# Attention's first units with constants, small loads and work in another order, and other counts of unit products in the routing stage

## The diff under test

Constants are made in another order: first `last1` and `linit`, after which VectorE may begin (`SCANNED`), then the rest; `ew` and `u_d` are no longer cleared, since the host pads them. `u` is loaded at once in one load, and the gate's weights in one padded load of 128 x 420 floats, as soon as the first decays are there; ScalarE instead of VectorE copies the identity into `ew`. VectorE makes `leading(0, 0)`, `decays(0, 1)` and `u_sum` before `keys(0, 0)`, and GpSimd scales unit 0 before it multiplies unit 1. TensorE makes 10 unit products before the first transposes and 7 after the first diagonal. In the routing stage 19 unit products stand where 8 were, one is put between the quarters of TAB0, and the later counts change from 4 to 3 and 5 to 6. ScalarE reads the number of tiles earlier.

```diff
--- before.py
+++ after.py
@@ -41,9 +41,10 @@
 RL = WL + 3 * PAIRS * P + H * HP2
 EW = 2 * D + GW
 FIRST = 2 * SB
-FILLED = 8 + 2 + 1 + 4
-SHAPED = FILLED + 4
-CONSTS = SHAPED + 4
+CLEARED = 3
+SCANNED = CLEARED + 1
+FILLED = SCANNED + 3 + 2 + 1 + 4
+CONSTS = FILLED + 3
 HEADS = (0, 2, 4, 6, 1, 3, 5, 7)
 LEAD = 6
 
@@ -238,7 +239,9 @@
 
 
         consts = sem("consts")
-        small_in = sem("small_in")
+        u_in_s = sem("u_in_s")
+        ew_in = sem("ew_in")
+        ew_done = sem("ew_done")
         u_sum_done = sem("u_sum_done")
         w_in = [sem(f"w_in{i}") for i in range(SLOTS)]
         raw_in = [sem(f"raw_in{i}") for i in range(SLOTS)]
@@ -432,7 +435,11 @@
         def _(pool):
             for x in (rp_done, rk_done):
                 pool.sem_inc(x, LEAD)
-            for t in (last1, ident[:], linit[0], linit[1], ew, u_d, before[:], zrow[:]):
+            for t in (last1, linit[0], linit[1]):
+                nc.gpsimd.memset(t, 0.0).then_inc(consts, 1)
+            pool.wait_ge(consts, CLEARED)
+            nc.gpsimd.memset(last1[:, :, P:Q], 1.0).then_inc(consts, 1)
+            for t in (ident[:], before[:], zrow[:]):
                 nc.gpsimd.memset(t, 0.0).then_inc(consts, 1)
             for t in (ones[:], tri[:]):
                 nc.gpsimd.memset(t, 1.0).then_inc(consts, 1)
@@ -442,17 +449,12 @@
                 nc.gpsimd.iota(t[:], pattern, base=base, channel_multiplier=down,
                                allow_small_or_imprecise_dtypes=True).then_inc(consts, 1)
             pool.wait_ge(consts, FILLED)
-            nc.gpsimd.memset(last1[:, :, P:Q], 1.0).then_inc(consts, 1)
             nc.gpsimd.affine_select(out=ident[:], in_=ident[:], compare_op=ALU.not_equal, fill=1.0,
                                     base=0, pattern=[[-1, P]], channel_multiplier=1).then_inc(consts, 1)
             nc.gpsimd.affine_select(out=tri[:], in_=tri[:], compare_op=ALU.is_gt, fill=0.0,
                                     base=0, pattern=[[1, P]], channel_multiplier=-1).then_inc(consts, 1)
             nc.gpsimd.affine_select(out=before[:], in_=before[:], compare_op=ALU.is_gt, fill=-1.0,
                                     base=0, pattern=[[1, P]], channel_multiplier=-1).then_inc(consts, 1)
-
-            pool.wait_ge(consts, CONSTS)
-            pool.dma_start(xa[N:N + 1, :], zrow[:]).then_inc(sc_out, 16)
-            pool.dma_start(gate_by_token[N:N + 1, :], zrow[:, 0:1]).then_inc(gate_zero, 16)
 
             def products(b, c, i):
                 s = c % SLOTS
@@ -486,11 +488,14 @@
                     scaled(*after(*after(b, c)))
 
             whole(0, 0)
+            scaled(0, 0)
             whole(0, 1)
-            scaled(0, 0)
+            scaled(0, 1)
             whole(0, 2)
-            scaled(0, 1)
             whole(0, 3)
+            pool.wait_ge(consts, CONSTS)
+            pool.dma_start(xa[N:N + 1, :], zrow[:]).then_inc(sc_out, 16)
+            pool.dma_start(gate_by_token[N:N + 1, :], zrow[:, 0:1]).then_inc(gate_zero, 16)
             over_units(pool, step)
 
 
@@ -564,15 +569,7 @@
                       yT_done, w1l_done, w2l_done, xgl_done, hl_done, yg_done, wml_done, xlo_done, g6_done,
                       glo_done, ov_done):
                 dve.sem_inc(x, LEAD)
-            dve.wait_ge(consts, SHAPED)
-            for q in range(2):
-                half = slice(HP2 * q, HP2 * q + HP2)
-                for x in range(2):
-                    cols = slice(GW * x + D * q, GW * x + D * q + D)
-                    nc.vector.tensor_copy(ew.rearrange("p (a x) e -> p x a e", x=2)[half, x, :, cols],
-                                          ident[half, HP2 * q:HP2 * q + D].rearrange("p (o e) -> p o e", o=1)
-                                          .to_broadcast([HP2, 2, D])).then_inc(consts, 1)
-            dve.wait_ge(consts, CONSTS)
+            dve.wait_ge(consts, SCANNED)
 
             def flat(ap):
                 return ap.rearrange("p a t -> p (a t)")
@@ -638,14 +635,15 @@
                     leading(*after(*after(b, c)))
 
             decays(0, 0)
-            keys(0, 0)
             leading(0, 0)
             decays(0, 1)
+            dve.wait_ge(u_in_s, 16)
+            nc.vector.tensor_copy(u_sum, u_d.rearrange("p (a o) -> p a o", o=1).to_broadcast([P, PAIRS, HP2])).then_inc(u_sum_done, 1)
+            keys(0, 0)
+            leading(0, 1)
             keys(0, 1)
-            leading(0, 1)
-            dve.wait_ge(small_in, 96)
-            nc.vector.tensor_copy(u_sum, u_d.rearrange("p (a o) -> p a o", o=1).to_broadcast([P, PAIRS, HP2])).then_inc(u_sum_done, 1)
             diagonal(0, 0)
+            dve.wait_ge(consts, CONSTS)
             decays(0, 2)
             over_units(dve, step)
 
@@ -810,12 +808,18 @@
             for x in x_out:
                 act.sem_inc(x, 32)
             act.sem_inc(o_out, 16)
+            act.dma_start(u_d, u_in[:, :]).then_inc(u_in_s, 16)
+            act.wait_ge(w_in[0], 16)
+            act.dma_start(ew, wg_in[:, :, :]).then_inc(ew_in, 16)
             act.wait_ge(consts, CONSTS)
+            act.wait_ge(ew_in, 16)
             for q in range(2):
-                act.dma_start(u_d[HP2 * q:HP2 * q + D], u_in[q]).then_inc(small_in, 16)
-                for x, cols in ((0, slice(2 * D, EW)), (1, slice(0, GW))):
-                    act.dma_start(ew.rearrange("p (a x) e -> p x a e", x=2)[HP2 * q:HP2 * q + D, x, :, cols],
-                                  wg_in[q, x]).then_inc(small_in, 16)
+                half = slice(HP2 * q, HP2 * q + HP2)
+                for x in range(2):
+                    cols = slice(GW * x + D * q, GW * x + D * q + D)
+                    nc.scalar.copy(ew.rearrange("p (a x) e -> p x a e", x=2)[half, x, :, cols],
+                                   ident[half, HP2 * q:HP2 * q + D].rearrange("p (o e) -> p o e", o=1)
+                                   .to_broadcast([HP2, 2, D])).then_inc(ew_done, 1)
 
             def copy_k(b, c):
                 if c < CH - 1:
@@ -853,13 +857,11 @@
             over_units(act, step)
             act.wait_ge(dif_done, 1)
             nc.scalar.activation(ex, dif, ACT.Exp).then_inc(ex_done, 1)
+            tiles = tiles_used(act)
             act.wait_ge(gateT_done, 1)
             nc.scalar.copy(gate_T[0:UNITS, :], GATE).then_inc(gate_sb_done, 1)
             act.wait_ge(gate_sb_done, 1)
             act.dma_start(gate_by_token[0:N, :].rearrange("(i p) o -> i (p o)", p=P), gate_T[0:UNITS, :]).then_inc(gate_out, 16)
-
-
-            tiles = tiles_used(act)
 
             def x_part(t):
                 ready(act, gx_done, t)
@@ -941,6 +943,8 @@
                       fp_done, yf_done):
                 pe.sem_inc(x, LEAD)
             pe.wait_ge(consts, CONSTS)
+            for i in range(10):
+                pe.matmul(XP[:, 0:P], ident[:], ident[:], start=True, stop=True)
 
             def transpose_k(b, c):
                 ready(pe, kd_done, b * CH + c)
@@ -1029,8 +1033,10 @@
             transpose_k(0, 0)
             scores(0, 0)
             pe.wait_ge(u_sum_done, 1)
-            pe.wait_ge(small_in, 96)
             diagonal(0, 0)
+            for i in range(7):
+                pe.matmul(XP[:, 0:P], ident[:], ident[:], start=True, stop=True)
+            pe.wait_ge(ew_done, 4)
             over_units(pe, step)
 
 
@@ -1043,23 +1049,25 @@
             pe.matmul(COUNT, ones[:], cumt[:, :, UNITS - 1], start=True, stop=True).then_inc(count_done, 1)
             pe.matmul(RANK, ones[:], cumt.rearrange("p e i -> p (e i)"), start=True, stop=False)
             pe.matmul(RANK, before[:], oneh.rearrange("p e i -> p (e i)"), start=False, stop=True).then_inc(rank_done, 1)
-            fill(8)
-
-            def table(dst, v):
+            fill(19)
+
+            def table(dst, v, between):
                 for i in range(UNITS):
                     if i % CH == 0:
+                        if i:
+                            fill(between)
                         pe.wait_ge(pos_done, i // CH + 1)
                     ins = pe.matmul(dst, pos_oh[:, i, :], v[:, i, :], start=(i == 0), stop=(i == UNITS - 1))
                 return ins
 
             pe.wait_ge(first_done, 1)
-            table(TAB0, val_first).then_inc(tab0_done, 1)
+            table(TAB0, val_first, 1).then_inc(tab0_done, 1)
             pe.wait_ge(gate_done, 1)
             pe.transpose(GATE, gate, ident[:]).then_inc(gateT_done, 1)
             fill(8)
             pe.wait_ge(vals_done, 1)
-            table(TAB, vals).then_inc(tab_done, 1)
-            fill(4)
+            table(TAB, vals, 0).then_inc(tab_done, 1)
+            fill(3)
 
 
             tiles = tiles_used(pe)
@@ -1079,7 +1087,7 @@
                 return pe.matmul(dst, a_lo, b_hi, start=False, stop=last)
 
             transpose_g(0)
-            fill(5)
+            fill(6)
             pe.wait_ge(gate_sb_done, 1)
             pe.wait_ge(tables, 1)
             with pe.Fori(0, tiles) as t:
@@ -1181,11 +1189,13 @@
```

(6 more changed lines are left out.)

## The computation

```python
for t in range(S):                                  # S = 768, D = 48
    cur = einsum('bhd,bhe->bhde', u[None] * kt, vt)
    y[:, :, t] = einsum('bhd,bhde->bhe', rt, state + cur)
    state = wt[:, :, :, None] * state + einsum('bhd,bhe->bhde', kt, vt)
# x = y by tokens: 3072 x 384
do = (x @ w_skip) > 0
e = argmax(x[do] @ w_gate, axis=1)                  # 8 experts, gate = the expert's softmax share
x[do] += gate * (relu(x[do] @ w1[e]) @ w2[e])       # 384 -> 1024 -> 384
h = x @ w_in                                        # 384 -> 2048
out = (h * clip(h + 3, 0, 6) / 6) @ w_out           # 2048 -> 384
```

## Baseline

| what | value |
| --- | --- |
| time, median of three runs (lowest to highest) | 752.32 us (751.54 to 753.69) |
| profiled execution: its own time, its span | 753.17 us, 751.4 us |
| PE busy | 700.8 us (93%) |
| DVE, ACT, POOL busy | 415.7, 287.6, 145.0 us |
| chain that ended last, by engine | PE 80%, DVE 9%, issue 4%, DMA 2%, POOL 2% |
| chain's line `DMA attention<-wg_in_dram` | 1% |
| granted TensorE clock in 40 slices of the span | 9 (tenths) in all but the tenth (5), the 20th (8) and the 21st (7) |

### Its profile

How to read it: one execution, slowest core, us unless ns; L and a number is a source line. 1 busy time by engine, 2 the same in 40 slices (tenths; PEclk the granted TensorE clock), 3 DMA queues, 4 the chain that set the end, 5 groups by cost and what they waited for, 6 DMA issues and landing times.

```text
span 751.4 us, 13851 instructions
## 1 busy us (share of the span) xinstructions
PE 700.8 (93%) x4999; PEld 605.4 (81%) x4999; DVE 415.7 (55%) x590; ACT 287.6 (38%) x523; POOL 145.0 (19%) x190
## 2 busy tenths in 40 slices
PE   1899898979999999947999999999999999999997
PEld 1777777769999999946888888888888888888885
DVE  5899999974666767644654433433343343334332
ACT  0234242412555555533543333433243333334332
POOL 8344444212444444440000000000000000000000
PEclk9999999995999999987999999999999999999999
DMA  8788887126565555533430200200020010001001
GB/s 339 259 285 306 305 296 274 65 79 260 186 225 210 201 215 211 203 100 123 114 118 1 84 0 0 84 0 0 0 84 0 0 55 29 0 0 43 0 1 42
DMA packets 27789, 90.10 MB, mean 120 GB/s; under 512 B 4306, under 2 KB 13582, under 8 KB 22516
## 3 DMA queue, kind: packets, MB, share of 16 engines
q1 hardware_dynamic: 17232, 74.03, 27.9%
q10 hardware_dynamic: 7524, 9.47, 3.6%
q0 software_dynamic: 3008, 6.28, 2.5%
HBM read 73.26 MB, written 17.32 MB: 121 GB/s over the span
## 4 chain that ended last, share of the span: by engine, by line
PE 80%; DVE 9%; issue 4%; DMA 2%; POOL 2%; ACT 1%; ACTq 1%; POOLq 0%; DVEq 0%; SPq 0%
PE psum L1077 23%; PE psum L1079 23%; PE psum L1078 23%; PE psum L1013 3%; DVE attention L584 2%; DVE attention L603 2%; DVE attention L620 1%; PE psum L1052 1%; PE psum L1115 1%; DVE attention L611 1%; DMA attention<-wg_in_dram 1%; PE psum L962 1%; PE psum L972 1%; PE psum L1025 1%; PE psum L1073 1%
## 5 line engine op out<-in xcount | busy, mean ns | idle before, releaser
L785 DVE SCALAR_TENSOR_TENSOR last<-last,psum 128x512 f32<-128x512 f32 x96 | 66.0, 687 | 158.0 <-ACT last L915 158.0
L915 ACT ACTIVATE last<-psum,three 128x512 f32<-128x512 f32 x96 | 66.2, 689 | 155.5 <-PE psum L1079 155.5
L1077 PE MATMUL psum<-xT_hi,wm_hi 128*128 128x512 f32 x288 | 113.2, 393 | 1.6 <-DVE xT_lo L770 1.6
L1078 PE MATMUL psum<-xT_lo,wm_hi 128*128 128x512 f32 x288 | 112.7, 391 | 0.0
L1079 PE MATMUL psum<-xT_hi,wm_lo 128*128 128x512 f32 x288 | 112.5, 391 | 0.0
L1077 PE MATMUL psum<-g_hi,wm_hi 128*128 128x512 f32 x288 | 112.5, 391 | 0.0
L1079 PE MATMUL psum<-g_hi,wm_lo 128*128 128x512 f32 x288 | 112.2, 389 | 0.0
L1078 PE MATMUL psum<-g_lo,wm_hi 128*128 128x512 f32 x288 | 112.0, 389 | 0.0
L789 DVE TENSOR_TENSOR g_lo<-last,g_hi 128x512 fp32r<-128x512 f32 x96 | 66.5, 693 | 67.3 <-ACT g_hi L918 67.3
L918 ACT CAST g_hi<-last 128x512 fp32r<-128x512 f32 x96 | 59.7, 622 | 74.6 <-DVE last L785 74.6
L1077 PEld LDWEIGHTS psum<-xT_hi,wm_hi 128*128 128x128 f32 x288 | 54.4, 189 | 14.1 <-issue 2.9
(11 more groups left out here) (137 smaller groups left out, 1131.4 us busy)
## 6 DMA issues: line engine op xcount, KB each, us to landing
experts<-w_in_dram SPq DMA_DIRECT2D x17, 1536.0 KB, 6.7
attention<-wrkv_dram SPq DMA_DIRECT2D x24, 1024.0 KB, 7.1
attention<-wrkv_dram SPq DMA_DIRECT2D x24, 260.0 KB, 4.1
last<-wm_in_dram SPq DMA_DIRECT2D x16, 384.0 KB, 3.2
xa_dram<-attention ACTq DMA_DIRECT2D x24, 192.0 KB, 2.6
xb_dram<-attention ACTq DMA_DIRECT2D x24, 192.0 KB, 3.4
last<-xb_dram SPq DMA_DIRECT2D x6, 768.0 KB, 5.3
out_dram<-last SPq DMA_DIRECT2D x6, 768.0 KB, 3.8
```

What stands on the lines that cost most here:

```text
L785: nc.vector.scalar_tensor_tensor(out=g6[i], in0=rel[i], scalar=6.0, in1=FP[i], op0=ALU.min, op1=ALU.mult).then_inc(g6_done, 1)
L915: nc.scalar.activation(rel[i], FP[i], ACT.Relu, bias=three[:, 0:1]).then_inc(rel_done, 1)
L1077: pe.matmul(dst, a_hi, b_hi, start=first, stop=False)
L1078: pe.matmul(dst, a_hi, b_lo, start=False, stop=False)
```

## Forecast, written ahead of the run

TensorE, 80% of the chain behind both stretches, was taken as the bound, so savings should reach the end: 752.3 - 4 (start) - 5 (routing) = 743.3, with a little lost in later attention units 743.8 us, range 740.8 to 748.0.

## On the chip

Change in run time: -1.2%.

The changed kernel takes 743.9 us (741.7 to 745.08, four runs) against 752.74 us of the kernel before, run beside it: a ratio of 0.988 with a 95% interval of 0.985 to 0.991, so 8.8 us less. The profiled execution took 743.19 us with a span of 741.4 us, 10.0 us under the 751.4 us of before. PE is busy 703.0 us (95%), DVE 414.4, ACT 288.2, POOL 146.0.

What follows compares the result with a forecast made beforehand.

Steps and rivals of the forecast that it cites:

- The start: First attention unit: VectorE's scan begins sooner and the first diagonal's product follows sooner; gain about 4 us.
- The first scan: Start of the kernel: VectorE's scan begins with the first decays, near 5 us instead of 6.09 us.
- the first diagonal's product: First attention unit: the product on VectorE comes near 15.5 us instead of 19.66 us.
- The gate load: Start of the kernel: the load lands by 11 us, so ScalarE's copies don't hold the key copy long.
- Routing: Routing stage: idle TensorE filled, clock full, first expert product near 181.2 us instead of 186.22; gain about 5 us.
- the clock would stay full: Routing stage: no fall to half clock, which before lasted from 168 to about 185 us; TAB, fills and transposes take half as long.
- Nineteen unit products: Routing stage: they take 4.6 us and reach to 167.6 us, when the first quarter of pos_oh comes.
- The first table: Routing stage: TAB0 ends at its last quarter, 1.7 us earlier.
- The stated fallback: Routing stage: if the clock falls in spite of the fills, routing gives 1 us and the time is about 747.5 us.
- The late gate load: Start: 215 KB load lands late, ScalarE holds up the first unit, clock falls anyway: 755 us; slower had chance 0.03.

## Looking back

### Why the prediction came out near the time, and where its steps missed

**The main cause.** The kernel is 8.8 us faster, and the part at the start makes most of it: the first unit's work in another order, the constants and small loads earlier, and unit products on TensorE. With the start's edits alone, routing untouched, it took 743.62 us, 7.5 us less than the runs of the kernel before beside it (ratio 0.9895, 0.987 to 0.992); that can't be told from the whole change's ratio of 0.988 (0.985 to 0.991). Attention ended 5.1 and 5.8 us earlier in the two traces of the changed kernel (151.4 and 150.9 us against 156.5 and 156.7), and the routing stage from there to the first expert product took 26.7 and 27.1 us instead of 29.7 and 29.6. From the first expert product to the end the two pairs of traces differ by 1.9 us in favour of the changed kernel and by 0.3 us against it, so nothing of the gain is shown to arise there. These differences go with the entry to the dense layer, where the half clock (TensorE at 1.2 instead of 2.4 GHz) lasted 13.7 us in the one trace of the changed kernel and 20.5 us in the other, against 17.0 and 17.1 us before. (In the kernel before it stands at 331 to 349 us, so the slices of the page with a lower clock there are the 18th and the 19th, not the 20th and the 21st.)

**The start: 4 us forecast, 5.1 and 5.8 measured; the mechanism was right, the term too small.** The first scan was forecast near 5 us and came at 4.76; the first diagonal's product was forecast near 15.5 and came at 14.95 instead of 19.66. The order of the work is the largest piece. With the old order of VectorE's and GpSimd's first operations put back, and early constants, loads and unit products kept, u_sum stood at 16.53 us behind work on unit 1's data, and attention ended at 154.3 us, 3.1 us later than in the mean of the changed kernel's two traces. The gate load, asked for at 4.68 us, released ScalarE at 11.46, near the 11 us forecast; the key copy behind it began at 13.68, some 2.4 us after the transposes were done. It cost nothing: TensorE took the keys up only at 18.09 us behind the unit products, and without these at 15.93 us, after a wait for VectorE.

Missing from the start's sum was what the unit products do: I priced unit 0 with TensorE's durations of the kernel before, carried that gain to the end as it stood, and had no term for TensorE's rate in unit 1. Without the unit products unit 1's 16 scores took 2.08 us instead of 1.16, VectorE waited 0.96 and 1.09 us for TensorE in that unit, and attention ended at 153.0 us, 1.85 us later. The two pieces make 4.95 of about 5.5 us, if they may be added, and each rests on one trace. Five traces with the changed start put the end of attention anywhere from 150.9 to 152.4 us, so the piece of the order is clear of that spread and that of the unit products barely. What the earlier constants and loads, and the identity copies moved off VectorE (0.68 us of its work), are worth by themselves was not tried.

**Routing: 5 us forecast, 2.5 to 3.0 measured; the step that failed is that the clock would stay full.** Nineteen unit products were to fill TensorE's idle time up to the first quarter of the one-hot tiles, after which the clock "should then stay full". They do fill it, but in both traces of the changed kernel the clock fell to half within them: in the first at 158.4 us, 1.6 us after an idle stretch of 1.7 us (155.06 to 156.78 us) that stands ahead of them. The products, forecast at 4.6 us, took 6.0. The first table ended 15.7 us after attention instead of 16.1 before, where the sum had 1.7 us less. A second fall came at 172.1 us, 2.2 us after another idle 0.9 us, and slowed the last unit products before the experts, which had been lengthened from 5 to 6. In all, half clock covered 10.2 us of the stage in either trace.

With more unit products in both idle stretches one trace had no half clock at all, the first table ended near 165.6 instead of 167.0 us, and the first expert product came at 175.8 instead of 178.1 (attention had ended 0.5 us earlier in it): 24.9 us from the end of attention, 4.7 to 4.8 us less than before. That the idle stretches made the clock fall is not shown by it. The four times of that kernel (741.32 to 744.88 us) don't resolve the 2.3 us. The same idle stretch of 1.7 us stood in the kernel before with routing's edits alone, and there the 19 products kept the full clock and took 4.4 us. And in the changed kernel without the start's unit products the clock fell a second time, at 169 us, with TensorE busy without an idle stretch for the 10 us before. What decides when the clock falls stays open.

**Who made routing's gain is not settled by the counts alone.** On the kernel before, routing's edits gave 0.4% (0.2 to 0.6), and in its one trace they went with a half clock of 6.8 instead of 17.1 us. But on top of the start's edits they gave nothing that can be measured: with the start alone the half clock was 10.2 us, the same as with the whole change, and the stage took 26.5 and 25.6 us against 26.7 and 27.1. So the two parts' gains are not shown to add. Why the half clock is shorter when attention ends 5 us earlier, with the same instructions and the same idle stretches in routing, stays open as well.

The stage's time isn't a property of its instructions alone. With the changed routing it took 26.7 and 27.1 us in the two traces of the changed kernel, but 25.2 us with the old order of the first work and 25.0 us without the start's unit products, where the half clock covered 6.8 us and lay elsewhere. So almost all of the forecast 5 us appeared in single executions even without the idle stretches filled. Two traces of one kernel agreed on the half clock in routing (17.1 and 17.1, 10.2 and 10.2 us), but the traced executions aren't the typical ones: both of the kernel before had a mean clock of 0.975 and took 753.2 us, while 20 of 24 others had 0.976 to 0.982 and the shortest took 748.45 us. How much of the 2.5 to 3.0 us the median execution gains is therefore not known.

**The fallback and the other side.** The stated fallback, 747.5 us with 1 us from routing if the clock falls all the same, was too high: the clock did fall, but for 10.2 us in routing instead of 17.1, and the start gave more than its 4 us. The late gate load, the strongest way to a slower kernel, didn't happen. The total of 743.8 us stands 0.1 us from the median because the start's term was about 1.5 us too small and routing's about 2.2 us too large; that the two errors nearly cancel is luck, and single executions of the changed kernel lie between 741.7 and 745.08 us.

### What to carry to other kernels

Cost a fill of an idle stretch at both clocks: 19 unit products took 4.4 us in some traces here and 6.0 us in others, and at the lower clock a fill sized for the higher one becomes a delay. In the first unit of a pipeline, look in each engine's program order for an operation that the next engine waits for, standing behind work on data that arrives later. Here the profile put a wait of only 0.97 us before such an operation, and the whole reordering of which it was a part let attention end 3.1 us earlier. Time two parts of a change together and apart before their gains are added, and take more than one trace of each where the granted clock differs from execution to execution.

### What the runs showed of the hardware

- The granted clock in the windows can't be trusted at the very start. In the kernel without the start's unit products the stretch from 18 to 22 us says 1.00 while 16 scores take 2.08 us at 19.90, against 1.16 us at 27.75. Two windows of that trace:

```profile
18.00:20.00 2.00, 2.00 (x18) 1.67 (x18) 1.34 (x2) 0.58 (x2) 2.00 (x4) 1.00 0.98 402
20.00:22.00 2.00, 2.00 (x20) 1.78 (x24) 1.86 (x3) 0.00 (x0) 2.00 (x3) 1.00 1.05 427
```

  The duration of a known product is the better sign there. The Trainium skill, page "TensorE: Matmul & The Clock Gate", section "Part 1: The HAM clock gate", warns that the trace's clock events have been seen to be unreliable and should be cross-checked; these rows agree.
- Half clock in routing came to the same total in both traces of a kernel (17.1, 10.2 and 10.2 us) though its places moved by some microseconds, while at the entry to the dense layer it differed (13.7 and 20.5 us in the two traces of the changed kernel). An idle stretch of 1.7 us was followed within 1.6 us by half clock in some traces and by more than 5 us of full clock in others. In one trace the clock fell at 169 us after 10 us in which TensorE had no idle stretch.
- One load of 210 KB took 6.7 us to land while the 1 MB loads of another queue ran beside it; in the kernel before, four loads of 3.4 KB each, made of many short rows and issued 1.9 to 4.6 us later, took 6.9 to 8.2 us. The Trainium skill, page "DMA: Bandwidth & Descriptors", section "Queues, rings and completion order", has each DMA engine take turns between the queues that have work. No run here tried these loads without the big ones beside them, so what they waited for is not shown.
